# Moving the last pair's exponentials and masks, and reading the first expert's rows without the last token block

**Profile.** The page is one execution under the profiler, slowest core; times in us unless marked ns, Lnnn a source line. Parts: engine busy times, 40 slices in busy tenths (PEclk is TensorE's granted clock), DMA queues, the critical chain, the costliest instruction groups (busy, mean ns, idle before and its releaser), DMA issues.

```text
span 656.0 us, 13729 instructions
## 1 busy us (share of the span) xinstructions
PE 609.1 (93%) x4302; PEld 548.9 (84%) x4302; DVE 530.3 (81%) x1017; ACT 439.4 (67%) x727; POOL 291.8 (44%) x294
## 2 busy tenths in 40 slices
PE   4687989999999999999999999899898999999995
PEld 3464877988888888989889898898688999999995
DVE  5999979899899897998998998117448878788761
ACT  2667567887887786868968877636346755667540
POOL 0648656755765764756567558422400111011111
PEclk9979978999999999999999999999797999999998
DMA  8936600010010010000000000150396765766400
GB/s 317 415 133 219 228 5 5 1 33 1 1 33 1 1 34 1 7 26 0 28 4 0 16 2 1 31 227 33 116 397 216 270 244 197 282 210 263 148 15 19
DMA packets 17789, 68.59 MB, mean 105 GB/s; under 512 B 1998, under 2 KB 6606, under 8 KB 15056
## 3 DMA queue, kind: packets, MB, share of 16 engines
q1 hardware_dynamic: 16000, 63.27, 26.0%
q0 software_dynamic: 1744, 4.73, 2.0%
HBM read 54.33 MB, written 14.45 MB: 105 GB/s over the span
## 4 chain that ended last, share of the span: by engine, by line
PE 69%; ACT 12%; issue 9%; POOL 5%; DVE 4%; DVEq 0%; DMA 0%; ACTq 0%; POOLq 0%; SPq 0%
PE p_a L1286 8%; PE p_s L1215 6%; PE p_o L1253 6%; PE p_b L1308 4%; PE p_t L1232 4%; PE p_b L1286 4%; PE p_b L1310 4%; PE p_s L1513 4%; PE p_b L1309 4%; PE p_t L1513 3%; PE p_s L1490 3%; PE p_t L1490 3%; ACT arena L873 2%; POOL w_out_lo L726 2%; ACT pen L861 2%
## 5 line engine op out<-in xcount | busy, mean ns | idle before, releaser
L375 DVE MAX8 top<-arena 128x8 f32<-128x576 f32 x288 | 200.4, 745 | 7.4 <-ACT arena L854 7.4
L378 DVE MATCH_REPLACE8 arena<-top,arena 128x576 f32<-128x576 f32 x216 | 158.6, 741 | 0.0
L687 POOL TENSOR_TENSOR arena<-arena,pen 128x576 f32<-128x576 f32 x72 | 103.3, 1457 | 27.0 <-ACT pen L861 26.8
L1286 PE MATMUL p_a<-xT,wff 128*128 128x128 f32 x768 | 96.1, 280 | 1.3 <-ACT h_sb L900 1.3
L1286 PEld LDWEIGHTS p_a<-xT,wff 128*128 128x128 f32 x768 | 89.7, 193 | 3.5 <-ACT h_sb L900 1.7
L1253 PE MATMUL p_o<-arena,probsT 128*128 128x65 f32 (+1 forms) x720 | 86.7, 264 | 2.3 <-ACT probsT L881 2.3
L1253 PEld LDWEIGHTS p_o<-arena,probsT 128*128 128x128 f32 (+1 forms) x720 | 82.0, 183 | 7.8 <-issue 3.1
L1232 PE MATMUL p_t<-ident,arena 128*128 128x128 f32 x324 | 57.2, 287 | 18.7 <-ACT arena L873 18.7
L861 ACT ACTIVATE pen<-arena,biases 128x576 f32<-128x576 f32 x72 | 52.1, 774 | 23.6 <-POOL biases L681 23.5
L1232 PEld LDWEIGHTS p_t<-ident,arena 128*128 128x128 f32 x324 | 40.7, 150 | 29.0 <-ACT arena L873 24.4
L720 POOL TENSOR_TENSOR h_sb<-h_sb,turns 128x512 f32<-128x512 f32 x32 | 40.2, 1277 | 53.3 <-ACT turns L905 53.3
(11 more groups left out here) (186 smaller groups left out, 1321.8 us busy)
## 6 DMA issues: line engine op xcount, KB each, us to landing
arena<-in_w SPq DMA_DIRECT2D x8, 2048.0 KB, 8.9
wff<-in_w SPq DMA_DIRECT2D x8, 2048.0 KB, 9.7
slot_rows<-y_now SPq DMA_DIRECT2D x1, 4626.0 KB, 14.8
wff<-in_w_out SPq DMA_DIRECT2D x1, 4096.0 KB, 17.8
wff<-in_w_in SPq DMA_DIRECT2D x1, 4096.0 KB, 15.4
wff<-slot_rows SPq DMA_DIRECT2D x8, 385.5 KB, 3.8
arena<-in_vones SPq DMA_DIRECT2D x2, 1300.0 KB, 13.0
q_sb<-in_q SPq DMA_DIRECT2D x36, 64.0 KB, 1.9
```

The lines of the kernel that those rows point to most:

```text
L375: nc.vector.max(best, src).then_inc(top_step, 1)
L378: nc.vector.match_replace(work[:, a, :], best, src, LOWEST).then_inc(top_step, 1)
L687: nc.gpsimd.tensor_tensor(s_sb[:, t, :], s_sb[:, t, :], pen[:, t % 2, :], ALU.subtract).then_inc(masked, 1)
L1286: last = mm(bank_c[:, P * n:P * n + P], w_in[:, k, P * f:P * f + P], xT[:, k, :], start=(k == 0), stop=(k == KC - 1))
```

**Timings so far.**

| | before |
|---|---|
| median of 3 runs (lowest to highest) | 659.23 us (654.45 to 659.65) |
| the profiled execution: own time / span | 657.8 us / 656.0 us |
| PE (TensorE) matmul busy | 609.1 us (93%) |
| DVE (VectorE) busy | 530.3 us (81%) |
| ACT (ScalarE) busy | 439.4 us (67%) |
| POOL (GpSimd) busy | 291.8 us (44%) |
| chain that ended last | PE 69%, ACT 12%, issue 9%, POOL 5%, DVE 4% |
| mean granted TensorE clock | 0.97 of full |

**Reference program.**

```python
# attention: batch 2, 8 heads, 576 queries, head_dim 64
scores = scale * (q @ k.T)
kth = np.partition(scores, -32)[..., -32:-31]
attn = softmax(np.where(scores >= kth, scores, -1e9))
x = attn @ v                                   # 1152 tokens x 512
# dense layer, 512 -> 2048 -> 512
h = x @ w_in
x = (h * np.cos(h)) @ w_out
# experts, 8 of 512 -> 1024 -> 512, capacity 288
logits = x @ w_gate
expert_idx = argmax(logits)
gate_w = softmax(logits)[expert_idx]
for i in range(N):                             # in token order
    e = expert_idx[i]
    if counts[e] < capacity:
        disp[e, counts[e]] = x[i]; pos[i] = counts[e]; counts[e] += 1; keep[i] = True
y = np.maximum(disp @ w1, 0) @ w2
out[i] = gate_w[i] * y[expert_idx[i], pos[i]]  # where keep[i], else 0
```

**Patch.** In the order of work of a block, GpSimd now does the bias and the masks of the last pair (`3`) before it gates pieces 0 and 1 of the dense layer; ScalarE takes the last pair's exponentials before it rounds `g` (`high_g` of pieces 0 and 1); VectorE does its `low_g` 0 and 1 and its reciprocals a little later. Block 1's order changes likewise. After block 7 the softmax exponentials of the logits are taken earlier and their weights are formed before the gating.

The rows of the first expert are read from DRAM as soon as the eight first blocks have landed. The last block's tokens for that expert are added by matmuls: a 128 x 192 table `places`, one where a token of block 8 has that slot, is multiplied with the block's rows, and the rows read back are added to it by matmuls with the identity. The last block's scatter waits for that read. The two extra columns (weight and number) are read again afterwards. The unused matmuls are 8 in place of 30. The second expert's rows are read after the last block has landed.

```diff
@@ sync
             sp.wait_ge(rows_sent, 16 * (NBLK - 1))
-            sp.wait_ge(last_row_sent, 16)
             sp.wait_ge(y_ready, NBLK)
             expert_rows(0, 0, 0)
             sp.dma_start(w2_raw[0], w2_d[0]).then_inc(w2_in[0], 16)
+            sp.wait_ge(last_row_sent, 16)
             expert_rows(1, 1, 0)
+            sp.wait_ge(rows_in[0], 16)
+            at, n = ROUNDS[0]
+            sp.dma_start(rows[0][0:n, :, DM:ROW], slots_d[at:at + NSB * n, DM:ROW].rearrange(
+                "(s p) r -> p s r", p=n)).then_inc(numbers_in, 16)
             sp.dma_start(w1_raw[1], w1_d[1]).then_inc(w1_in[1], 16)
@@ vector
             def body(i):
-                pair_top(i, 0, range(0, 4))
+                pair_top(i, 0)
                 low_g(i - 2, 0)
                 low_g(i - 2, 1)
-                pair_top(i, 0, range(4, 7))
-                pair_top(i, 1, range(0, 6))
+                pair_top(i, 1)
                 reciprocals(i - 1)
-                pair_top(i, 1, range(6, 7))
                 pair_top(i, 2)
...
+                dve.wait_ge(numbers_made, 1)
+                link(nc.vector.tensor_scalar(r_slot[:, first:NBLK], rank, base, total, ALU.add, ALU.add))
                 nc.vector.tensor_scalar(slot[:, first:NBLK], rank, base, total, ALU.add, ALU.add).then_inc(slot_ready, 1)
+                nc.vector.tensor_scalar(places, slot_numbers, r_slot[:, first:NBLK], None,
+                                        ALU.is_equal).then_inc(places_made, 1)
...
             fraction(1)
+            weigh_first()
             gated(0)
...
             fraction(2)
-            weigh_first()
             gated(2)
...
+                if begin:
+                    if E == 0:
+                        dve.wait_ge(numbers_in, 16)
+                    keep(E, j, turn, n)
                 sum_unit(E, 4, n)
...
             low_x(0, ROUNDS[0][1])
-            keep(0, 0, 0, ROUNDS[0][1])
@@ gpsimd body, blocks 2 to 8
                 fraction(i - 1, 1)
+                bias(i, 3)
+                masks(i, 3)
                 gated(i - 1, 0)
                 gated(i - 1, 1)
-                bias(i, 3)
-                masks(i, 3)
                 fraction(i - 1, 2)
...
             for j in range(last):
                 send(j, 0)
+
+            pool.wait_ge(rows_in[0], 16)
             send(last, 1)
@@ scalar body, blocks 2 to 8
                 copy_pT(i, 8)
-                high_g(i - 1, 0)
-                high_g(i - 1, 1)
                 exp_tile(i, 6)
                 exp_tile(i, 7)
                 copy_h(i - 1, 2)
                 copy_pT(i, 9)
+                high_g(i - 1, 0)
+                high_g(i - 1, 1)
@@ scalar, after the last block
             copy_h(last, 1, own_banks)
+            exp_logits(0, last, 0)
             cosines(last, 0)
             copy_h(last, 2, own_banks)
             high_g(last, 0)
             high_g(last, 1)
-            exp_logits(0, last, 0)
@@ tensor
             up_half(last_blk, 2, 0, own_banks)
+            up_half(last_blk, 2, 1, own_banks)
             ranks(0, last_blk, 0)
-            up_half(last_blk, 2, 1, own_banks)
...
-            turn_rows(0, 0, 0, ROUNDS[0][1])
+            pe.wait_ge(logits_copied, NBLK)
+            pe.wait_ge(y_copied, NBLK)
+            pe.wait_ge(places_made, 1)
+            for k in range(KC):
+                mm(p_x[k // 2][:, SLOTS * (k % 2):SLOTS * (k % 2) + SLOTS], y_now[:, P * k:P * k + P], places,
+                   start=(k % 2 == 0), stop=False, skip_group_check=True)
+
+            for n in range(IDLE_TURNS):          # 8, was 30
+                mm(p_t[:, 0:512], w_out_hi[:, 0, 0:P], w_out_hi[:, n % FC1, :], start=True, stop=True)
+
+            pe.wait_ge(rows_in[0], 16)
+            n = ROUNDS[0][1]
+            for k in range(KC):
+                for s in range(NSB):
+                    at = n * (NSB * (k % 2) + s)
+                    last = mm(p_x[k // 2][:, at:at + n], rows[0][0:n, s, P * k:P * k + P], ident[0:n, 0:n],
+                              start=False, stop=True, skip_group_check=True)
+                if k % 2 == 1:
+                    last.then_inc(xe_ready, 1)
```

More of the change, by code:

```diff
@@ L51 @@
 UP_UNITS, UNITS = 4, 6
-IDLE_TURNS = 30
+IDLE_TURNS = 8
 FAR = float(1 << 80)
@@ L160, in build @@
         r_dif, r_exp, r_raw, r_hot, r_pos = (table(NBLK, NE) for _ in range(5))
-        r_max, r_sum, r_rank, r_base = (table(NBLK) for _ in range(4))
+        r_max, r_sum, r_rank, r_base, r_slot = (table(NBLK) for _ in range(5))
         seen = table(NBLK, NE)
+        places = piece(SLOTS)
+        slot_numbers = arena[:, 16416:16416 + SLOTS]
         slot = sb("slot", [P, NBLK], I32)
@@ L217, in build @@
         kept = sem("kept")
+        numbers_made, places_made, numbers_in = sem("numbers_made"), sem("places_made"), sem("numbers_in")
         oe_ready, oe_copied = sem("oe_ready"), sem("oe_copied")
@@ L660, in _ @@
                 low_x(NE, ROUNDS[1][1])
-                keep(NE, 0, NE // 2, ROUNDS[1][1])
                 expert_round(dve, 1, expert)
@@ L799, in _ @@
                            allow_small_or_imprecise_dtypes=True).then_inc(table_step, 1)
+            nc.gpsimd.iota(slot_numbers, [[1, SLOTS]], base=0, channel_multiplier=0,
+                           allow_small_or_imprecise_dtypes=True).then_inc(numbers_made, 1)
             pool.wait_ge(table_step, 1)
@@ L996, in second_body @@
                 copy_pT(i, 4)
+                cosines(i - 1, 0)
                 copy_pT(i, 5)
+                exps(i, 2)
                 copy_o(i, 0)
-                cosines(i - 1, 0)
-                exps(i, 2)
-                copy_h(i - 1, 2)
+                pens(i, 3)
                 high_g(i - 1, 0)
@@ L1004, in second_body @@
                 copy_pT(i, 6)
-                copy_h(i - 1, 3)
+                copy_h(i - 1, 2)
                 scores(i + 1, 2)
                 copy_pT(i, 7)
-                pens(i, 3)
+                copy_h(i - 1, 3)
                 copy_pT(i, 8)
@@ L1090, in _, with exp_logits @@
             copy_yT(last - 1)
+            def exp_logits(lo, hi, part):
+                act.wait_ge(r_dif_ready, part + 1)
+                nc.scalar.activation(r_exp[:, lo:hi, :], r_dif[:, lo:hi, :], ACT.Exp).then_inc(r_exp_ready, 1)
             copy_logits(last - 1)
             copy_h(last, 1, own_banks)
+            exp_logits(0, last, 0)
             cosines(last, 0)
@@ L1096, in _ @@
             high_g(last, 1)
-            def exp_logits(lo, hi, part):
-                act.wait_ge(r_dif_ready, part + 1)
-                nc.scalar.activation(r_exp[:, lo:hi, :], r_dif[:, lo:hi, :], ACT.Exp).then_inc(r_exp_ready, 1)
-            exp_logits(0, last, 0)
             cosine(last, 2)
@@ L1438, in _ @@
             mm(totals, ones[:, 0:1], r_hot[:, last_blk, :], start=False, stop=True).then_inc(counted, 1)
-            for n in range(IDLE_TURNS):
-                mm(p_t[:, 0:512], w_out_hi[:, 0, 0:P], w_out_hi[:, n % FC1, :], start=True, stop=True)
             def turn_rows(E, j, turn, n):
```

**Forecast.** TensorE, busy nearly throughout the blocks, was taken as the bound, so blocks give back only its idle: about 5 us, plus 3.9 us before the experts, about 9 us off 659.2. Forecast 650.5 us, range 645.5 to 656 us.

**Outcome.** The edit saved 1.3% of the run time.

| | before | after |
|---|---|---|
| median (lowest to highest) | 658.42 us (654.45 to 659.65, 4 runs) | 649.9 us (648.67 to 650.59, 4 runs) |
| ratio | | 0.9873, 95% interval 0.9831 to 0.9914 |
| profiled span, granted clock | 656.0 us, 0.970 | 648.5 us, 0.971 |

The kernel is 8.5 us faster.

The account below looks back on a forecast made before the run.

Parts of the forecast that it names:

- Each looped block gives back only TensorE's idle time of 0.4 us: Blocks 2 to 7: with the casts off the exponential's path, each gives back only TensorE's idle, 0.4 us.
- The longest wait for an exponential: Last block: TensorE's longest wait, 3.2 us, was put here, where bias also waited for gating; 2.8 us counted.
- The casts, moved later: Blocks: a risk that ScalarE's two g_hi casts, now later, hold something else; no size given.
- The seam: Before the experts: the read hangs on the eighth scatter instead of the last block's, making this stretch 3.9 us shorter.
- The read: Before the first expert: rows read after the eighth scatter, done at 473.1 us at the latest.
- places matmuls: Before the first expert: TensorE needs the table at about 470.8 us, then under 1 us of matmuls.
- the 8 unused matmuls: Before the first expert, behind the table's matmuls: 0.307 us each, 2.5 us, ending at about 474.2 us.
- The later loads: Last block's scatter and second expert's loads come a little later, with more than 10 us until they are needed.
- The strongest way to the other side: First expert: 22 unused matmuls fewer lower TensorE's clock; half speed for 9.21 us, about 659 us; no separate chance.

**Why the prediction was right, and where its terms were not.**

The prediction was 650.5 us and the kernel takes 649.9 us. The main cause of the gain is the order of work in the blocks: with that part alone the kernel took 647.9 us (ratio 0.9855 to the kernel before), and with the rest of the change alone 658.2 us (ratio 1.0005). That the total came out is luck: three misses nearly cancelled. Up to the last logits the blocks gave 9.1 us in the profile in place of 5, the stretch before the experts 1.5 us in place of 3.9, and the experts, put at nothing, took 3.9 us more.

- *Each looped block gives back only TensorE's idle time of 0.4 us.* Right. ScalarE's two casts of 1.14 us left the path of the last pair's exponential, and TensorE, then busy 269.8 of 270.4 us, set the pace. Blocks 2 to 7 gave 2.5 us against 2.4 foreseen: five of them got 0.2 to 0.6 us shorter, and the sixth, of 47.06 us, had no such wait and didn't change.
- *The longest wait for an exponential, 3.2 us, is in the last block and gives 2.8 us there.* The step failed: the wait was placed by argument, not looked up. It stood at 92.7 us, in block 1, whose order the change also touches. Block 1 gave 4.4 us, and with its order alone changed the kernel took 652.6 us (ratio 0.9900). That is more than the wait, because the clock was better too: behind the wait the granted clock had been 0.50 for 5 us, and in the same place after the change it was 0.91. The last block gave 1.5 us: its waits of 0.4 us for the exponential and of 1.0 us for the copied probabilities are gone. Another 0.75 us came between it and the last logits, from the order of work after block 8.
- *The casts, moved later, might hold something else.* This was named as a risk and given no size. It is the greatest number of the case: with ScalarE's order alone changed in blocks 2 to 8 the kernel took 688.3 us, 30 us more than before, because VectorE stood 2.6 us in the middle of its next top search, and more elsewhere, for casts that now came later. The change moves this cast back by 4.2 us and VectorE's use of it by 4.3 us, and with those two orders alone blocks 2 to 7 were as short as with all three (270.7 against 270.4 us). GpSimd's order alone also cost 30 us: ScalarE stood 2.7 us at the casts for a gating that had been moved back, with the exponential behind them. Added to the other two orders it gained 1.3 us in the last block of the profile, which the times are too wide to show. The Trainium skill, in "TensorE: Matmul & The Clock Gate", in its section "Architectural detail: the array is 16× 32×32, not 1× 128×128", says that ScalarE and VectorE take their queues strictly in order; these waits of 2.6 and 2.7 us, with later work behind them, agree.
- *The seam, the stretch between the last block and the first expert, is 3.9 us shorter, because the rows are read without waiting for the last block.* It was 1.5 us shorter, from the last logits to the first expert (13.56 to 12.08 us). The read ended in time, but the matmuls on the way were mis-sized: the two sets of places matmuls took 2.4 us of the path in place of under 1 us (the granted clock was 0.59 in the first 5 us after the last logits and 0.73 in the next), the adding of the rows by matmul came as 16 instructions and took 1.9 us where 8 transposes took 0.8 us, and the 8 unused matmuls held the path for 2.6 us, as foreseen (2.5 us), though the rows already lay there: they had landed 3.7 us or more before the adding began.
- *The later loads have more than 10 us until they are needed.* That held for the second expert and failed for the third. The copy of the first expert's weights and numbers was moved back on VectorE; SyncE waits for it before it fetches the third expert's rows and w1. ScalarE stood 6.0 us for w1, TensorE 3.7 us, and the experts took 3.9 us longer in the profile. With the copy made as early as the later experts make theirs, and nothing else altered, the kernel took 644.8 us (ratio 0.9798, 0.9770 to 0.9826, where the change as it stands has 0.9873, 0.9831 to 0.9914).
- *The strongest way to the other side was the clock.* It didn't happen as told: from 10 to 45 us after the last logits the granted clock was 1.00. (From 45 to 50 us it was 0.53, behind the wait for w1.) It is a real price all the same: without any unused matmuls the clock stood at 0.50 from 460 to 470 us, and the first expert's first stage took 11.6 us in place of 9.3. The time was 648.5 us (ratio 0.9862), so in that kernel the sooner start and the lower clock about cancelled. With no unused matmuls and the copy early the same places had 0.67 and 10.9 us, and the time, 644.6 us, was again that of the 8 with the copy early (644.8 us). The Trainium skill, in "TensorE: Matmul & The Clock Gate", in "What's actually happening", has the clock gate pass either half or all of the pulses, 1.2 or 2.4 GHz; the 0.50 and 1.00 of these profiles agree.

What stays open: what the changed seam is worth once the copy is early. The blocks alone gave 0.9855 (0.9823 to 0.9888), the whole with the early copy 0.9798 (0.9770 to 0.9826), so 0 to about 1%; the two profiled executions both span 646 us, but that of the early copy is the slowest of its five. Nor was the seam with the early copy run without the new order in the blocks. What a fall of the clock costs in the experts is open too: the profile before has one there (0.74 and 0.57 in two steps of 5 us) and so has the profile after (0.53 and 0.79), while other executions of the same old code had none.

**What to carry to other kernels.**

When work of several blocks is interleaved in fixed program orders, an operation that is moved on one engine must be followed on the engine that uses its result and on the one that feeds it: ScalarE's move alone and GpSimd's alone cost 30 us each, and with VectorE's move beside them they gained 4. Look up where the longest of a sum of waits stands before giving it to a place. When a copy or a release is moved later on its engine, follow the semaphore to the queue that waits for it: here a 0.2 us copy gated the loads of the third expert, and putting it early was worth 5 us, where the whole change had gained 8.5.

**What the hardware showed that was not expected.**

- Four 96 x 96 pieces took 0.49 us as transposes and 1.03 us as matmuls with the identity that add to the bank, with twice the instructions in the trace. It isn't the clock, which was 1.00 for both; at a granted 0.50 the same matmuls took 1.86 us.
- After waits of 1.5 and 0.8 us in the first expert TensorE's clock fell to 0.50 in some executions and stayed at 1.00 in others, with the same code there.
- Six matmuls put into idle time to hold the clock ran at the lower level themselves (a granted 0.50, 0.49 us each, against 0.31 us each in the mean for the 30 of the kernel before), so they took more room than their count times that duration.
